# Routing steps spread over three heads, the first W2 split in heads 3 to 6, and two weight requests at other times, in attention with two mixture-of-experts layers

### Which function is being tuned?

```python
# q, k, v: (4, 8, 1152, 64)
q_pool = q.reshape(B, H, S // 2, 2, D).mean(axis=3)
attn = softmax(q_pool @ k.T / sqrt(D));  x = attn @ v      # -> x: (2304, 512)
# first MoE: skip gate, 8 experts of 512 -> 1024 -> 512
do = x @ w_skip > 0;  e = argmax(x @ w_gate);  g = softmax(x @ w_gate)[e]
x[do] = x[do] + g * (relu(x[do] @ w1[e]) @ w2[e])
# second MoE: 8 experts of the same size, and an output gate
e = argmax(x @ w_gate2);  g = softmax(x @ w_gate2)[e] * sigmoid(x @ w_output_gate)[e]
out = g * (relu(x @ w1[e]) @ w2[e])
```

### Which lines change?

The 18 routing steps of a batch stand in three heads, with other numbers of steps behind each maximum, and its scatters start one head later. The W2 split of expert 0 is done a quarter each in heads 3 to 6 behind maximum 10; W2 of expert 2 is requested after head 8. W1 of expert 2 is requested after expert 0's tiles, and both weights of expert 2 of the second MoE after the first tile's copy there. In `tile_route` the counts are updated ahead of the wait for the send buffer. The unread identity transposes stay as they are.

```diff
--- before.py
+++ after.py
@@ -266,8 +266,9 @@
         RANKS_IN = [(b + 1) * H + 1 for b in range(B - 1)]
         RT_STEPS = 18
         RT_CHAIN = RT_STEPS - 1
-        RT_GAPS = {(0, 5): range(4), (0, 10): range(4, 8), (1, 5): range(10, 14), (1, 10): range(14, 18)}
-        SCATTER_IN = {at + 2 + n: (b, range(2 * n, 2 * n + 2)) for b, at in enumerate(RANKS_IN) for n in range(TB // 2)}
+        RT_GAPS = {(0, 5): [0], (0, 10): [1, 2, 3], (0, NBLK): [4, 5], (1, 5): [6], (1, 10): [7], (1, NBLK): [8, 9],
+                   (2, 5): [10, 11], (2, 10): [12, 13, 14, 15], (2, NBLK): [16, 17]}
+        SCATTER_IN = {at + 3 + n: (b, range(2 * n, 2 * n + 2)) for b, at in enumerate(RANKS_IN) for n in range(TB // 2)}
 
         def has(g):
             return 0 <= g < NH
@@ -318,6 +319,7 @@
                 eng.dma_start(xs[ds(c + (m * E + e) * RS, PN), :], padrow[:, :]).then_inc(pads[m] if e else pad_first[m], 16)
         NTC = 10
         WCH = 4
+        SPLIT_IN = [3, 4, 5, 6]
         WF = FC // WCH
 
         block = ctx.enter_context(nc.Block())
@@ -565,7 +567,7 @@
                     pe.wait_ge(v_in[u], 16 * nth(g))
                     wait(pe, norm, HEAD_NORM * (g - 1) + 3)
                     for b, at in enumerate(RANKS_IN):
-                        if g == at:
+                        if g == at + 1:
                             pe.wait_ge(rt_chain, b * RT_CHAIN + 9)
                 pe.wait_ge(exp_done, KT * g + 3 * group + 3)
                 for t in range(3 * group, 3 * group + 3):
@@ -681,8 +683,8 @@
                             sums(h - 1)
                     if t == 5 and before:
                         back_values(h - 1)
-                    if t == 6 and h in RANKS_IN:
-                        ranks_of_batch(RANKS_IN.index(h))
+                    if t == 6 and h - 1 in RANKS_IN:
+                        ranks_of_batch(RANKS_IN.index(h - 1))
                     if t == 6 and before:
                         back_logits(h - 1)
                     if t == 7 and after:
@@ -882,9 +884,9 @@
                         s_out(h - 1)
                     if has(h):
                         exps(h, t)
-                    if h == NH - 1 and 1 <= t <= WCH:
+                    if h in SPLIT_IN and t == 4:
                         act.wait_ge(w2_in[0], 16)
-                        w2_high(0, 0, [t - 1])
+                        w2_high(0, 0, [SPLIT_IN.index(h)])
                     if has(h + 2) and t == 3:
                         qh_out(h + 2, 1)
                     if t == 7 and has(h + 1):
@@ -893,14 +895,17 @@
                 if h == 1:
                     load_w1(0)
                     load_w2(0)
+                if h == SPLIT_IN[-1] + 2:
+                    act.wait_ge(w_lo[0], 1)
+                    load_w2(2)
                 if h == NH - 1:
                     load_w2(1)
                     load_w1(1)
 
             for h in range(FIRST, LAST):
                 body(h)
-                if h in RANKS_IN:
-                    route_exps(RANKS_IN.index(h))
+                if h - 1 in RANKS_IN:
+                    route_exps(RANKS_IN.index(h - 1))
             route_exps(B - 1)
 
             def route_acts(i):
@@ -922,9 +927,9 @@
                 nc.scalar.copy(xT, PS[:, XTB, 0:DM].rearrange("p (c n) -> p c n", c=DC)).then_inc(xt_out[m], 1)
                 if m == 0:
                     act.wait_ge(out_done, NH)
-                    act.wait_ge(w_lo[0], 1)
-                    load_w2(2)
-                    load_w1(2)
+                else:
+                    load_w2(E + 2)
+                    load_w1(E + 2)
                 start = 0
                 for e in range(E):
                     w = m * E + e
@@ -946,11 +951,14 @@
                         nc.scalar.copy(xT, PS[:, XTB, 0:DM].rearrange("p (c n) -> p c n", c=DC)).then_inc(xt_out[m], 1)
                         if m == 0:
                             route_acts(i)
+                    if w == 0:
+                        load_w1(2)
                     if w + 3 < 2 * E:
                         act.wait_ge(w_lo[m], end + 1)
-                        load_w2(w + 3)
                         act.wait_ge(h_done[m], end * 2)
-                        load_w1(w + 3)
+                        if e < E - 1:
+                            load_w2(w + 3)
+                            load_w1(w + 3)
                     start = end
                 if m == 0:
                     route_acts(start)
@@ -1127,8 +1135,12 @@
                         ins.then_inc(w_lo[m], 1)
 
             def body(h):
-                first = RANKS_IN.index(h) if h in RANKS_IN else None
-                second = RANKS_IN.index(h - 1) if h - 1 in RANKS_IN else None
+                routing = [(late, b) for b, at in enumerate(RANKS_IN) for late in range(3) if h == at + late]
+
+                def route_in(place):
+                    for late, batch in routing:
+                        for n in RT_GAPS.get((late, place), ()):
+                            route_step(batch, n)
                 for b in range(NBLK):
                     if has(h + 1):
                         block_max(h + 1, b)
@@ -1141,19 +1153,14 @@
                             k_low(h + 2, 2)
                         if b == 7:
                             q_low(h + 2)
-                    for late, batch in enumerate((first, second)):
-                        if batch is not None:
-                            for n in RT_GAPS.get((late, b), ()):
-                                route_step(batch, n)
+                    if h in SPLIT_IN and b == 10:
+                        w2_low(0, 0, 0, [SPLIT_IN.index(h)])
+                    route_in(b)
                 if has(h + 1):
                     negate_max(h + 1)
-                if h == NH - 1:
-                    w2_low(0, 0, 0)
                 if has(h - 1):
                     divide(h - 1)
-                if first is not None:
-                    route_step(first, 8)
-                    route_step(first, 9)
+                route_in(NBLK)
 
             for h in range(FIRST, LAST):
                 if h == 0:
@@ -1233,16 +1240,16 @@
                 then_wait(vec.scalar_tensor_tensor(out=tden3[:, :], in0=toe[:, :], scalar=1.0, in1=tden2[:, :],
                                                    op0=ALU.add, op1=ALU.mult))
                 then_wait(vec.reciprocal(ob[:, C_G:C_G + 1], tden3[:, :]))
-                dve.wait_ge(os_free, i + 1)
-                vec.tensor_copy(os_, ob).then_inc(os_done, 1)
                 dve.wait_ge(t_rank, i + 1)
                 then_wait(vec.tensor_tensor(tx[:, :], PS[:, RKB, 0:NR], regbase[:, :], ALU.add))
                 then_wait(vec.tensor_tensor_reduce(out=tx[:, :], in0=tx[:, :], in1=tR[:, :], scale=1.0, scalar=0.0,
                                                    op0=ALU.mult, op1=ALU.add, accum_out=tpf[:, 0:1]))
+                then_wait(vec.tensor_tensor(Racc[:, :], Racc[:, :], tR[:, :], ALU.add))
+                vec.tensor_copy(Raccb[:, :], Racc[:, :]).then_inc(rt_acc, 1)
+                dve.wait_ge(os_free, i + 1)
+                vec.tensor_copy(os_, ob).then_inc(os_done, 1)
                 dve.wait_ge(os_done, i + 1)
                 vec.tensor_tensor(tpu[:, :], tpf[:, :], tinv[:, :], ALU.add).then_inc(t_pos, 1)
-                then_wait(vec.tensor_tensor(Racc[:, :], Racc[:, :], tR[:, :], ALU.add))
-                vec.tensor_copy(Raccb[:, :], Racc[:, :]).then_inc(rt_acc, 1)
                 assert seq[0] == NTC, seq
 
             for m in range(2):
```

### What does the profiler show before the change?

One profiled execution on the slowest core, in us unless ns is written; L12 is line 12 of the kernel. 1 busy time (PEld: TensorE's weight loads), 2 busy tenths in 40 slices (PEclk: granted clock), 3 DMA queues, 4 the chain that ended last, 5 costly groups with the idle time before them and its releaser, 6 DMA issues.

```text
span 1200.3 us, 22144 instructions
## 1 busy us (share of the span) xinstructions
PE 1136.9 (95%) x7821; PEld 934.8 (78%) x7821; DVE 771.9 (64%) x1710; ACT 543.3 (45%) x945; POOL 436.1 (36%) x335
## 2 busy tenths in 40 slices
PE   7999999999999999999977999999979999999996
PEld 5767767677677776776756999999869999999995
DVE  6667677776787766877462777766745564565551
ACT  3555555555555555555422444544324334334320
POOL 0766666576656775567750000000000000100000
PEclk9999999999999999999988999999979999999999
DMA  5262222232222322222147801454864454151100
GB/s 123 62 208 67 63 70 60 69 93 67 69 61 70 96 73 63 59 69 57 44 173 253 317 27 41 162 199 162 299 216 175 179 183 167 42 178 35 35 18 14
DMA packets 74398, 132.61 MB, mean 110 GB/s; under 512 B 11040, under 2 KB 29472, under 8 KB 74320
## 3 DMA queue, kind: packets, MB, share of 16 engines
q10 hardware_dynamic: 26240, 69.22, 15.7%
q1 hardware_dynamic: 43424, 50.58, 15.6%
q0 software_dynamic: 4656, 11.79, 3.0%
HBM read 106.12 MB, written 19.24 MB: 104 GB/s over the span
## 4 chain that ended last, share of the span: by engine, by line
PE 77%; DVE 16%; DMA 2%; POOL 1%; issue 1%; ACTq 0%; ACT 0%; SPq 0%; POOLq 0%; DVEq 0%
PE PS L723 22%; PE PS L573 8%; PE PS L489 7%; DVE mx L1020 7%; PE PS L556 6%; PE PS L736 6%; PE PS L543 6%; PE PS L737 6%; PE PS L740 6%; PE PS L557 4%; DVE arena_a L994 3%; DVE KA L1003 2%; DVE KA L1000 2%; PE PS L586 1%; PE PS L610 1%
## 5 line engine op out<-in xcount | busy, mean ns | idle before, releaser
L441 POOL TENSOR_TENSOR arena_a<-arena_a,arena_p 128x576 f32<-128x576 f32 x224 | 327.0, 1460 | 143.4 <-ACT arena_p L839 127.7
L1020 DVE TENSOR_REDUCE mx<-PS 128x1 f32<-128x384 f32 (+1 forms) x480 | 249.6, 552 | 156.9 <-PE PS L543 151.4
L723 PE MATMUL PS<-moe,W 128*128 128x128 f32 x2432 | 281.0, 277 | 2.3 <-ACT moe L922 2.3
L723 PEld LDWEIGHTS PS<-moe,W 128*128 128x128 f32 x2432 | 278.1, 193 | 4.7 <-ACT moe L922 2.9
L839 ACT ACTIVATE arena_p<-PS 128x576 f32<-128x576 f32 x288 | 187.6, 652 | 149.9 <-PE PS L557 144.8
L556 PE MATMUL PS<-QHT,KA 128*128 128x288 f32 x576 | 198.6, 348 | 0.5 <-ACT QLT L850 0.5
L543 PE MATMUL PS<-KA,QHT 128*128 128x384 f32 (+1 forms) x480 | 171.8, 359 | 10.3 <-DVE mx L1020 9.6
L1124 DVE TENSOR_TENSOR W2L<-W2R,W2H 128x1024 fp32r<-128x1024 f32 x148 | 175.1, 1245 | 5.0 <-ACT W2H L811 5.0
L557 PE MATMUL PS<-QLT,KB 65*128 65x288 f32 x576 | 169.3, 297 | 0.0
L811 ACT CAST W2H<-W2R 128x1024 fp32r<-128x1024 f32 x148 | 144.3, 1048 | 46.6 <-PE PS L740 41.1
L573 PE MATMUL PS<-arena_p,arena_a 128*64 128x288 f32 x1152 | 160.5, 414 | 1.1 <-issue 1.1
(11 more groups left out here) (173 smaller groups left out, 1211.4 us busy)
## 6 DMA issues: line engine op xcount, KB each, us to landing
W<-in_moe_w ACTq DMA_DIRECT2D x16, 2048.0 KB, 14.4
W2R<-in_moe_w ACTq DMA_DIRECT2D x16, 2048.0 KB
moe<-xs SPq DMA_DIRECT2D x40, 258.0 KB, 4.3
arena_a<-in_k SPq DMA_DIRECT2D x32, 288.0 KB, 2.9
arena_a<-in_v SPq DMA_DIRECT2D x32, 288.0 KB, 2.7
KB<-KA SPq DMA_DIRECT2D x32, 288.0 KB
arena_a<-in_q SPq DMA_DIRECT2D x32, 256.0 KB, 3.2
xs<-padrow SPq DMA_DIRECT2D x8, 258.0 KB, 4.0
```

The lines of the kernel that those rows point to most:

```text
L441: nc.gpsimd.tensor_tensor(Acc[u], Acc[u], P[u][:, t, :], ALU.add).then_inc(acc_step, 1)
L723: last = nc.tensor.matmul(PS[:, HB + f // 4, (f % 4) * PN:(f % 4 + 1) * PN], W1[s][:, d, f * PN:(f + 1) * PN], xT[:, d, :], start=(d == 0) ...
L1020: vec.reduce_max(mx3[0:n, t, c:c + 1], PS[0:n, MXB + b % 2, 0:KB_], AX.X).then_inc(pr_max, 1)
```

### What were the times without the change?

| what | value |
|---|---|
| median of 3 runs | 1208.31 us (1203.83 to 1208.9) |
| the profiled execution's own time, its span | 1202.06 us, 1200.3 us |
| busy: TensorE, VectorE, ScalarE, GpSimd | 95%, 64%, 45%, 36% |
| chain that ended last | TensorE 77%, VectorE 16%, DMA 2% |
| VectorE, block maximum (x480) | 552 ns each |
| GpSimd, addition of exponentials (x224) | 1460 ns each |
| VectorE, quarter of W2's low part (x148) | 1245 ns each |
| load of a row tile, issue to landing | 4.3 us median |
| scatter of a tile's rows, issue to landing | 2.2 / 4.7 / 7.5 us (min / median / max) |
| granted clock of TensorE, 648 to 666 us | 0.81 |

### What was predicted before the run?

The prediction took TensorE to set the pace in attention, but not everywhere. Its terms, 3.7 + 2.5 + 6 + 3 = 15 us off 1208, gave 1193 us, range 1187 to 1202.

### Faster or slower?

Run time went down by 0.72%.

| | before | after |
|---|---|---|
| median of 13 runs | 1206.42 us (1201.98 to 1209.02) | 1196.88 us (1194.68 to 1200.73) |
| the profiled execution's own time, its span | 1202.06 us, 1200.3 us | 1196.63 us, 1194.9 us |

The ratio is 0.9928 with a 95% interval of 0.9914 to 0.9942: 0.72% faster, 8.7 us. The two profiled executions lie 5.4 us apart, since that of before is among its quick ones. What a stage is worth is therefore read from the traces, and the whole from the ratio.

What follows compares the result with a forecast made beforehand.

Steps and rivals of the forecast that it cites:

- Routing heads: Attention, three heads with routing steps: four steps in one early pause cost some 1.2 us each; spreading them wins 3.7 us.
- End of attention: Last head: moving the W2 split to heads 3 to 6 shortens GpSimd's additions; 2.5 us counted.
- the prediction's way to a slower kernel: Heads 3 to 6: W2 pieces cost 4 x 1.2 us, bunched weights still delay second tiles; about 1213 us, slower 0.04.
- Start of the first MoE: Second tile's rows load without 4 MB of weights beside: 4.4 us plus about 2 of the clock, 6 counted.
- What the moved requests cost afterwards: First MoE: W1 of expert 2 comes an expert later; no cost was counted for it.
- Start of the second MoE: Between the MoEs: last scatter shorter by 2.3 us, about 1 us from updating counts earlier; 3 counted.
- The new order of the counts: Between the MoEs: updating the counts ahead of the send buffer's wait wins about 1 us.
- The clock: Start of the first MoE: TensorE ran at a granted clock of 0.81 after its pause; about 2 us to win.

### Why was the prediction right on the direction and long on the sum?

**The outcome.** The kernel became 0.72% faster (ratio 0.9928, 0.9914 to 0.9942; 1206.42 to 1196.88 us). The main cause lies in attention. VectorE's work no longer stands where TensorE waits for it: the routing steps alone gave a ratio of 0.9974, the W2 split in heads 3 to 6 alone 0.9982 (its interval reaches 1.0006), and both together, with every weight request at its old time, 0.9947, about three quarters of the whole. That last kernel also had the new order of the counts, which by its trace costs 1.6 us. In the two profiled executions the changed kernel leads by 5.90 us at the last divisor of attention and by 5.44 at the end: all that it won in the two MoEs it lost there again.

The measured 1196.88 us lie inside the predicted 1187 to 1202, but the sum of 15 us was too long by 6, and part of the hit is luck. The kernel before came out at 1206.42 us and not at the 1208 that the sum was taken from. And the work that the traces show is worth 5.4 us; the rest of the 8.7 goes with the clock, which was lower in many runs of the kernel before and which the sum did not have in attention (below).

**Routing heads: right.** The prediction read from the spacing of the last maxima that the head with four routing steps in one early pause takes 19.66 us instead of 18.43, and took 3.7 us for three heads. After the change those heads take 18.43 us, 3.5 us in all; with the routing steps moved alone they fell by 1.28, 1.26 and 1.25 us.

**End of attention: right, with one thing left out.** Predicted were 2.5 us for taking the W2 split out of the last head. The lead grows from 3.88 us at the last maximum to 5.90 at the last divisor, 2.0 us; with the split moved alone it was 2.7. The difference is the scatters, which the prediction did not count: one head later, two of them stand ahead of GpSimd's additions in the last head, which start 6.80 us behind the last maximum instead of 5.69. With the routing steps and scatters moved and the split left in its place, this stretch took 3.3 us more than in the kernel before. GpSimd's seven additions fell from 13.91 to 10.73 us, as VectorE's subtractions no longer run beside four of them. The Trainium skill, "GPSIMD Engine Reference", section 1 (Specifications), says that GpSimd shares its SBUF interfaces with VectorE, with contention for VectorE instructions that have two SBUF inputs. The trace agrees: the subtractions W2L<-W2R,W2H have two, and beside them an addition took 2.2 us instead of 1.4. The price in heads 3 to 6 was nothing that shows, 18.4 us each; the prediction's way to a slower kernel did not occur.

**Start of the first MoE: right in mechanism, too long in size.** Predicted were 6 us from loading the second tile without 4 MB of weights beside it: 4.4 of a wait and 2 of the clock behind it. The load fell from 6.37 to 2.72 us and TensorE's 4.44 us pause went away. The clock's part came too: from the second tile's transposes to the next tile's matmuls TensorE was busy for 7.64 us at a granted clock of 1.00, and before for 9.87 at 0.77, 2.2 us. But the whole gain is 4.2 us (41.32 us from the last divisor to the first tile's output, 45.48 before). TensorE now waits 1.45 us for VectorE's low part of the hidden values, which stands behind four W2 subtractions of 4.6 us together. The first W1 matmuls start 0.5 us later behind the divisor (23.4 us, not 22.9), and the new order of the counts puts VectorE's output another 0.5 us back. The pause for the rows had hidden the wait for VectorE.

**What the moved requests cost afterwards: the step that failed.** The prediction let W1 of expert 2 come "an expert later" at no cost. There it was the first of three 2 MB requests in a row on ScalarE's queue. The third held the queue for 4.61 us, ScalarE's conversion behind it started at 656.07 us, and TensorE waited 1.55 us for hidden values that ScalarE also makes. With W1 requested one expert later throughout, and so never more than two requests in a row, the longest request took 0.61 us, the conversion started at 652.25, and the loss of 1.90 us at tile 2 was 0.08.

**Start of the second MoE: wrong.** Predicted were 3 us, 2 of them from a shorter scatter and 1 from updating the counts ahead of the send buffer's wait. The scatter did fall from 7.03 to 4.30 us, but the weights moved beside the second tile's load, which took 7.02 us, and TensorE waited 1.6 us for VectorE's low part behind it. The first tile's transposes start 17.1 us behind the last output instead of 18.1; 0.5 us of this is only that VectorE writes that output later, so some 0.4 us of the shorter scatter arrive, and the wait takes more than that. From the last tile of the first MoE to the first of the second the kernel takes 37.41 us, against 36.19 before. Of the kernels with the new order of the counts, two with these requests moved took 37.41 and 36.02 us here and two with them at their old place 36.26 and 37.00; those with the old order took 35.60 to 37.46. So a loss from the requests is not shown, only that the gain is absent. Part of that spread is the clock: the 64 matmuls on W1 of the first tile took 8.90 us at a granted clock of 0.82 in one execution and 10.29 at 0.70 in another. With these two requests put back the changed kernel took 37.00 us here and was faster as a whole (ratio 0.9889, 0.9871 to 0.9906); the traces show 0.4 us of that, and its timed runs ran at a higher granted clock.

**The new order of the counts: wrong sign.** It was counted as 1 us won. The copy to the send buffer used to run while VectorE waited for TensorE's ranks and now stands behind them. Tiles 1 to 15 of the first MoE take 205.90 us with the new order and the old requests, and 204.31 us in the kernel before: in three of them VectorE's low part comes too late for TensorE, which loses 0.45 us each time. No kernel had the old order put back alone; the traces of all four kernels with the new order show these steps, and none of the three without it does.

**The clock: right as a term at the first MoE, left out in attention.** The prediction counted the granted clock only at the start of the first MoE. In attention a short wait also meets it, in some executions. In the kernel before, a routing head has a wait of 1.16 us and the clock stayed at 1.00; in the execution of the kernel with the split moved alone, whose code in this head is the same, the wait was 1.17 us, the clock of the 10 us around it was 0.83, and the head took 21.25 us instead of 19.68. At the end of attention a wait of 2.21 us was followed by 36 matmuls in 7.56 us at a granted clock of 0.63, where they took 4.59 at 1.00. The two levels are 1.2 and 2.4 GHz. The Trainium skill, "TensorE: Matmul & The Clock Gate", section "What's actually happening", puts it as "the default state is throttled, and activity releases the throttle". The traces agree as far as they go: the clock fell at waits of TensorE. The timed runs fit this. The kernel before took from 1199.91 us at a granted clock of 0.986 over the run to 1212.77 at 0.972, and 12 of 27 runs stand at 0.979 or below, while none of the changed kernel's 13 is below 0.981. With the routing steps moved alone, where the wait at the end of attention was 2.21 us, the median granted clock was 0.978; with both moves and the old requests it was 0.981. So besides the 5 us that the traces show, the change took away waits at which the clock fell in some runs. In which stage a timed run lost its clock is not known; the traces show it at the two waits in attention that the change removed, and at the starts of both MoEs, which it did not.

### What carries over to other kernels?

Look for the wait that a freed wait uncovers: of 6 us counted at the first MoE 4.2 came, as VectorE was next in line with a wait of 1.45 us. Ask also what else moves with a piece of work: the scatters one head later took 0.7 of 2.7 us at the end of attention. A weight request is not free for the engine that issues it: three of 2 MB in a row held ScalarE for 4.61 us, the second of two for 0.5 to 1.4. And before work is moved out of an engine's wait, check that it did not use that wait: a 0.43 us copy moved behind a 0.66 us wait cost 1.6 us over 15 tiles.

### What did the runs show of the hardware that had not been expected?

A wait of TensorE of about 1.2 us cost 1.2 us in one execution and 2.8 in another (heads of 19.68 and 21.25 us against 18.43), with the granted clock of the stretch at 1.00 and 0.83. One trace of such a place is not its price. Over 27 timed runs of one kernel the time went from 1199.91 us at a granted clock of 0.986 to 1212.77 at 0.972.

A 2 MB request took ScalarE's queue 0.4 to 0.6 us as the first or second of a row in most places, 0.7 to 1.4 us as the second at the starts of the MoEs in the kernels with the requests at their old place, and 4.61 and 4.55 us as the third. What holds the third is not shown; with no third in the row it was gone.
